# A two-layer token and channel mixer after attention: another order of parts, squares and turned rows in the transform between them

## The edit

The sine parts of a batch stand at places 1 and 2 of the five and the second cosine part at place 3. The first tile's sine product waits for three parts in place of four. `square_rows(1)` stands before the rounding of part 3 of batch 1 and `deviation(0)`, the root, before that of part 4, and both early weight groups are rounded behind them. The first two turns of normalised rows stand together behind `tokens(3)` in place of one behind `tokens(2)` and one behind `tokens(3)`; VectorE's orders of `normalise` and `rest_un` follow. The extra row of the second batch goes to bank 2 in place of bank 7, and turn 1 no longer waits until it is copied. `rest_spec(0, 4)` stands before `rest_fold(NH + 1)`, and `ch_tile(0)` behind two of the rest parts of `u` in place of four.

```diff
--- before.py
+++ after.py
@@ -387,15 +387,20 @@
         PARTS = 5
         EARLY, AHEAD = 2, 3
         UP_BANK = (6, 4, 5)
-        UN_AFTER = {2: (0,), 3: (1,), 4: (2, 3)}
+        ZERO_BANK = (7, 2)
+        UN_AFTER = {3: (0, 1), 4: (2, 3)}
         UN_NEXT = NF - TC
+
+        def part_of(i):
+
+            return ((0, 0), (0, 1), (1, 1), (1, 0), (2, 0))[i]
 
         def spec_part(b, i):
 
             o = bank[((0, 1, 6, 7, 0), (6, 2, 4, 7, 6))[b][i]]
             if i == PARTS - 1:
                 return o[0:1, 0:TOK], mid_hi[b][0:1], mid_lo[b][0:1]
-            d, cs = i // 2, i % 2
+            d, cs = part_of(i)
             return o[:, 0:(TOK, HALF_S)[cs]], spec_hi[b][cs][:, d], spec_lo[b][cs][:, d]
 
         def slot(t, mirror):
@@ -834,7 +839,7 @@
                     act.wait_ge(zero_mm, b + 1)
                     if b:
                         act.wait_ge(u2_done, 2)
-                    row = bank[7][0:1]
+                    row = bank[ZERO_BANK[b]][0:1]
                     nc.scalar.copy(mixed_zero[0:1, 0:HALF_D].rearrange("p (i e) -> p i e", e=2), by_freq(row[:, 0:HALF_D]))
                     nc.scalar.copy(mixed_zero[0:1, HALF_D:HALF_D + 1], row[:, HALF_D:HALF_D + 1])
                     nc.scalar.copy(mixed_zero[0:1, D - 1:HALF_D:-2], row[:, P:HALF_D])
@@ -886,12 +891,12 @@
             round_spec(1, 1)
             square_rows(0)
             round_spec(1, 2)
+            square_rows(1)
             round_spec(1, 3)
-            split_hi(act, first["mlp"])
+            deviation(0)
             round_spec(1, 4)
-            square_rows(1)
-            deviation(0)
-            split_hi(act, first["mlp"] + 1)
+            for f in range(EARLY):
+                split_hi(act, first["mlp"] + f)
             for t in range(2, B * NH):
                 copy_parts(t)
                 for m in UN_AFTER.get(t, ()):
@@ -1048,7 +1053,7 @@
                 if s == 0 and b == 1 or t == B * NS - 1:
                     bb = b - 1 if t < B * NS - 1 else b
                     for i in range(U_PARTS):
-                        if t == B * NS - 1 and i == ND:
+                        if t == B * NS - 1 and i == 2:
                             dve.wait_ge(mixed_mm, B * NS)
                             ch_tile(0)
                         src, at_u = u_part(i)
@@ -1143,8 +1148,8 @@
             rest_fold(NH)
             sum_tokens(NH + 2)
             rest_spec(0, 3)
+            rest_spec(0, 4)
             rest_fold(NH + 1)
-            rest_spec(0, 4)
             rest_fold(NH + 2)
             sum_rows(0)
             rest_spec(1, 0)
@@ -1152,12 +1157,12 @@
             sum_rows(1)
             for i in range(2, PARTS):
                 rest_spec(1, i)
-            normalise(0, 0)
-            normalise(0, 1)
             for m in range(TC):
+                normalise(0, m)
+                if m >= 2:
+                    rest_un(0, m - 2)
+            for m in range(2, TC):
                 rest_un(0, m)
-                if m < 2:
-                    normalise(0, m + 2)
             sum_rows(2)
             sum_rows(3)
 
@@ -1372,9 +1377,7 @@
                     pe.wait_ge(unlo_done, t)
                 elif t == 0:
                     pe.wait_ge(speclo_done, B * PARTS)
-                elif t == 1:
-                    pe.wait_ge(zero_done, B)
-                else:
+                elif t >= 2:
                     pe.wait_ge(unlo_done, t - 1)
                 for kt in range(ND):
                     last = pe.transpose(turn_bank(c, t)[:, kt * P:(kt + 1) * P], un_f[:, t % 2, kt * P:(kt + 1) * P], eye_f[:])
@@ -1429,14 +1432,14 @@
                 else:
                     pe.wait_ge(speclo_done, PARTS - 1)
                 for i in range(PARTS):
-                    if b == 0 and 1 <= i <= 3 and i != 1:
+                    if b == 0 and i in (2, 3):
                         pe.wait_ge(x2_done, 4 * ND)
                     if b and i == 3:
                         pe.wait_ge(zero_done, 1)
                     if i == PARTS - 1:
                         pe.wait_ge(speclo_done, PARTS * b + 1)
                     o, _, _ = spec_part(b, i)
-                    d, cs = i // 2, i % 2
+                    d, cs = part_of(i)
                     width_ = (TOK, HALF_S)[cs]
                     rows = slice(d * P, min((d + 1) * P, FOLD))
                     for kt in range(NH):
@@ -1456,7 +1459,7 @@
                 b, m = t // NH, t % NH
                 rows = slice(m * P, (m + 1) * P)
                 if m == 0:
-                    pe.wait_ge(speclo_done, PARTS * b + 4)
+                    pe.wait_ge(speclo_done, PARTS * b + 3)
                 if t == 1:
                     pe.wait_ge(both_done, NH + 2)
                     pe.wait_ge(x2_copied, NH + 2)
@@ -1480,7 +1483,7 @@
                     pe.wait_ge(cpart_done, t - 1)
                 cosine(cosine_bank(t)[:, 0:FREQ], rows).then_inc(c_mm, 1)
                 if m == 0:
-                    cosine(bank[7][0:1, 0:FREQ], slice(HALF_S, HALF_S + 1)).then_inc(zero_mm, 1)
+                    cosine(bank[ZERO_BANK[b]][0:1, 0:FREQ], slice(HALF_S, HALF_S + 1)).then_inc(zero_mm, 1)
 
             for kind, n in ORDER:
                 if kind == "ch":
```

## The computation

```python
# attention with sinks and a sliding window of 128: q, k, v (2, 8, 768, 64) -> x (2, 768, 512)
# block 1
theta = x @ w_theta
y = einsum('ts,bsd->btd', w_tok_r, x * cos(theta)) + einsum('ts,bsd->btd', w_tok_i, x * sin(theta))
u = x + y
x = u + maximum(u @ w_ch, 0.0)
# block 2
X = fft(fft(x, axis=1), axis=2)
u = x + real(X)
mu = mean(u, axis=-1); var = mean((u - mu) ** 2, axis=-1)
un = (u - mu) / sqrt(var + 1e-06)
out = u + maximum(un @ w_ch1, 0.0) @ w_ch2      # 512 -> 2048 -> 512
```

## Where the time went without the edit

| | before |
|---|---|
| time, median of 3 runs | 584.01 us (582.31 to 585.53) |
| the profiled execution: its own time, its span | 583.45 us, 581.7 us |
| TensorE busy | 566.3 us, 97% of the span |
| VectorE / ScalarE / GpSimd busy | 272.5 / 218.2 / 232.8 us |
| mean granted TensorE clock | 0.996 |
| chain that ended last, by engine | TensorE 77%, VectorE 11%, issue 4%, DMA 3%, ScalarE 2%, GpSimd 2% |

### One profiled run, no edit

The page is one execution under the profiler, slowest core; times in us unless marked ns, Lnnn a source line. Parts: engine busy times, 40 slices in busy tenths (PEclk is TensorE's granted clock), DMA queues, the critical chain, the costliest instruction groups (busy, mean ns, idle before and its releaser), DMA issues.

```text
span 581.7 us, 8720 instructions
## 1 busy us (share of the span) xinstructions
PE 566.3 (97%) x3401; PEld 468.0 (80%) x3401; DVE 272.5 (47%) x560; ACT 218.2 (38%) x525; POOL 232.8 (40%) x255
## 2 busy tenths in 40 slices
PE   7989999999999999999989999999999999999997
PEld 4767778888888889999758888888888888888885
DVE  6999979966575464454637510233101133111112
ACT  5888865635252245043566532321101111111010
POOL 7899998534334242832558754501000002000000
PEclk9999999999999999999989999999999999999999
DMA  8999011221000016000021442201000001000002
GB/s 197 271 223 272 4 56 49 63 89 36 2 2 0 2 46 195 31 0 1 2 70 39 115 138 77 68 1 72 1 0 1 1 1 54 20 0 1 0 1 73
DMA packets 10057, 33.10 MB, mean 57 GB/s; under 512 B 1424, under 2 KB 2064, under 8 KB 10000
## 3 DMA queue, kind: packets, MB, share of 16 engines
q1 hardware_dynamic: 9216, 30.58, 18.9%
q0 software_dynamic: 480, 1.57, 0.7%
q10 hardware_dynamic: 320, 0.39, 0.2%
HBM read 29.39 MB, written 3.15 MB: 56 GB/s over the span
## 4 chain that ended last, share of the span: by engine, by line
PE 77%; DVE 11%; issue 4%; DMA 3%; ACT 2%; POOL 2%; ACTq 0%; DVEq 0%; POOLq 0%
PE banks L1191 75%; DVE e_sb L940 3%; DMA stage<-dft_s 2%; DVE pt_own L968 2%; DVE pt_prev L969 1%; PE banks L1380 1%; PE banks L1279 1%; DMA q_in<-qT 1%; DVE wch_lo L346 1%; DVE cs_lo L346 0%; DVE u L1184 0%; POOL fold_f L651 0%; POOL fold_f L655 0%; ACTq L703 0%; DVE both L1068 0%
## 5 line engine op out<-in xcount | busy, mean ns | idle before, releaser
L1170 DVE SCALAR_TENSOR_TENSOR h_lo<-banks,h_hi 128x512 fp32r<-128x512 f32 x48 | 33.2, 691 | 187.6 <-ACT h_hi L908 187.6
L908 ACT ACTIVATE h_hi<-banks 128x512 fp32r<-128x512 f32 x48 | 28.7, 597 | 200.7 <-PE banks L1191 200.7
L1191 PE MATMUL banks<-w_hi,h_hi 128*128 128x512 f32 x192 | 75.7, 394 | 0.0
L1191 PE MATMUL banks<-un_hi,w_hi 128*128 128x512 f32 x192 | 75.2, 392 | 0.0
L1191 PE MATMUL banks<-un_lo,w_hi 128*128 128x512 f32 x192 | 75.0, 390 | 0.0
L1191 PE MATMUL banks<-w_lo,h_hi 128*128 128x512 f32 x192 | 74.9, 390 | 0.0
L1191 PE MATMUL banks<-un_hi,w_lo 128*128 128x512 f32 x192 | 74.8, 390 | 0.0
L1191 PE MATMUL banks<-w_hi,h_lo 128*128 128x512 f32 x192 | 74.8, 389 | 0.0
L340 POOL TENSOR_TENSOR w_lo<-stage_mlp,w_hi 128x512 fp32r<-128x512 f32 x32 | 41.6, 1323 | 34.3 <-ACT w_hi L326 34.3
L1191 PE MATMUL banks<-tok_hi,z_hi 128*128 128x512 f32 x192 | 50.3, 343 | 0.5 <-issue 0.5
L1191 PE MATMUL banks<-tok_lo,z_hi 128*128 128x512 f32 x192 | 50.0, 342 | 0.0
(11 more groups left out here) (174 smaller groups left out, 1157.5 us busy)
## 6 DMA issues: line engine op xcount, KB each, us to landing
stage_mlp<-w SPq DMA_DIRECT2D x16, 512.0 KB, 3.5
v_sb<-v SPq DMA_DIRECT2D x8, 576.0 KB, 21.1
stage<-w_tok SPq DMA_DIRECT2D x6, 768.0 KB, 5.1
k_in<-kT SPq DMA_DIRECT2D x14, 198.0 KB, 14.6
q_in<-qT SPq DMA_DIRECT2D x14, 192.0 KB, 16.0
stage<-dft_s SPq DMA_DIRECT2D x3, 768.0 KB, 4.4
out<-u SPq DMA_DIRECT2D x5, 256.0 KB, 2.0
stage<-w_theta SPq DMA_DIRECT2D x2, 512.0 KB, 10.9
```

What stands on the lines that cost most here:

```text
L908: nc.scalar.activation(h_hi[:, g % 3], bank[UP_BANK[g % 3]][:], ACT.Relu).then_inc(hhi_done, 1)
L1170: nc.vector.scalar_tensor_tensor(out=h_lo[:, g % 3], in0=bank[UP_BANK[g % 3]][:], scalar=0.0, in1=h_hi[:, g % 3].bitcast(F32), op0=ALU.max ...
L1191: return pe.matmul(o, lhsT, rhs, start=start, stop=stop, skip_group_check=True)
```

## Timing with the edit

Run time stayed within half a per cent, down by 0.42%.

The changed kernel takes 580.54 us (median of 20 runs, 578.97 to 582.28) against 582.83 us for the kernel before (20 runs, 580.84 to 587.68). The ratio is 0.9958, 95% interval 0.9947 to 0.9970: 0.42% faster, about 2.3 us. The profiled execution took 579.8 us with a span of 578.1 us, 3.6 us less than the span of before.

What follows compares the result with a forecast made beforehand. TensorE was taken as the limit, busy 97% of the span. Savings of 2.4 + 0.9 + 1.7 + 0.4 + 0.4 = 5.8 us, less 0.8 us for new short waits, gave 579.0 us, range 577.2 to 581.3.

Steps and rivals of the forecast that it cites:

- the start of the channel network: First product of the channel network on TensorE, at 311.19 us before, was to start near 306.2 us.
- The sum up to there: Savings on TensorE before the channel network: 2.4 + 0.9 + 1.7 + 0.4 + 0.4 = 5.8 us.
- new short waits: 0.8 us taken off the savings, as the table load delays a rounding and turns 2 and 3 closely follow their splits.
- that work behind that point would run as before: Behind the channel network's first product TensorE runs unchanged unless GpSimd is late; fourth weight group has about half a microsecond left.
- the strongest way to no gain: GpSimd limits the fourth weight group: TensorE stops 2 us or more, clock falls, giving back 2 + 1.7 us: 582.7 us.
- 1.7 us of clock: Behind the 2.4 us stop the granted clock was 0.51 for 3.5 us; without the stop 1.7 us comes back.
- A gain of over 0.5%: Whole kernel: faster by over 0.5% had chance 0.86, within 0.5% 0.12, slower 0.02.
- two moves for one wait: First normalised rows: squares and root about 2 us earlier and turn about 3 us later remove the 2.4 us wait.

## Review

### Why the prediction was right in its mechanism and too high in its size

**The main cause.** The kernel is faster because TensorE no longer stops for the first normalised rows (2.4 us, in profiled executions with a halved clock for about 3 us behind it) and for the copy of the extra row (0.9 us), and because a small stop of 0.5 us before a sine product went. It is faster by only 0.42% (582.83 to 580.54 us) because the fourth weight group then wasn't ready: a new stop of 1.9 us on GpSimd. With GpSimd's rests of that group made one step earlier the kernel took 577.82 us, 0.9926 of before, and the stop was gone; the same exchange in the kernel before gave 1.0013. With both moves against the 2.4 us put back, the stop was there again and the kernel took 581.10 us (0.9973).

**Right: the start of the channel network.** It was forecast at 306.2 us and came at 305.35 us, 5.84 us earlier than before; about 0.4 us of this lay ahead of the change already (the last rest of the token tables starts at 228.90 us against 229.32 us). So the sum up to there, 5.8 us less 0.8 us of new short waits, held: 2.4, 0.9, 0.7 and 0.5 us went, 0.5 and 0.2 us came, and the halved clock was gone from this execution.

**Wrong step: that work behind that point would run as before, with half a microsecond left on GpSimd.** The prediction priced a weight group at 2.52 us of GpSimd and counted about half a microsecond left before the fourth; TensorE stood 1.9 us. TensorE came 5.84 us earlier, and before only 0.36 us had been to spare, so GpSimd had to be 5.5 us earlier; it was 3.5 us earlier. All it had to give were its pauses, 5.1 us in all, and they were used up. Against them, it started 0.46 us later (295.46 against 295.00 us), since both early weight groups are now rounded behind the root, and its work grew by 1.2 us, from 21.7 us (295.0 to 321.9 us) to 22.9 us (295.0 to 318.4 us): the third weight group took 3.54 us in place of 2.52 us and the mixed rows before it 5.6 us in place of 4.8 us, while the last mixed rows took 0.6 us less. By these numbers, an estimate, a stop of some 0.9 us would have come with no longer work at all. The prediction did name GpSimd's lateness as the strongest way to no gain, at 2 us or more with a clock fall on top; the stop came with 1.9 us, the fall in neither of its two profiled executions. It should have stood in the sum, not beside it.

**Mis-sized: 1.7 us of clock, counted in full.** The profile of before showed the clock at 0.51 for 3.5 us behind the 2.4 us stop, and the sum took this for every execution. Of 40 executions of the kernel before, 13 had a mean granted clock of 1.00 for the whole span, so no such fall, with a median of 581.3 us; the other 27, some of whose falls may lie in the attention, had 583.0 us. So at most two thirds of the executions had this term, 1.1 us in the mean. What came back is less: by their mean granted clocks, these 40 lost 2.3 us each to the clock in the mean, and 32 executions of the changed kernel still lost 1.8 us, a difference of about 0.5 us with a wide scatter. With 4.5 - 2.6 = 1.9 us of stops saved that makes 2.4 us, and 2.3 us (1.7 to 3.1 by the interval) was measured. The 1.9 us include the 0.7 us wait in the channel step, which isn't shown to be the change's. The two profiled spans differ by 3.6 us because the one of before had the fall in full: 1.9 + 1.7 us.

**Open: whether the new stop brings falls.** A mean clock of 0.997 or less, a whole fall somewhere, was had by 25 of 40 executions of the kernel before, by 20 of 32 of the changed kernel, and by only 3 of 16 of three kernels that stop at neither place (fourth group first, alone or with one of the two moves put back). The attention is the same in all, so the stop of 1.9 us may bring a fall in executions that have no profile, as the prediction feared. But those 16 ran on a chip where the kernel before had 9 of 17, and the changed kernel's 12 on another; how often a fall stands exactly behind either stop isn't measured.

**Luck: the time came nearer than the gain.** The sum forecast a gain of 5.0 us, and 2.3 us was measured: about 1.9 us went in the stop and about 1.2 us in the clock, with some 0.4 us more than forecast on the way to the channel network. The time of 580.54 us lies within 577.2 to 581.3 us only because the start of 584.01 us, the median of three runs, was 1.2 us too high; twenty gave 582.83 us, and from there the same sum gives 577.8 us with an upper end of 580.1 us. A gain of over 0.5% had been given a chance of 0.86; the 0.42% that came (0.30% to 0.53%) had 0.12.

**Right without need: two moves for one wait.** The prediction let the earlier squares and root (about 2 us by its word; the table load came 5.0 us earlier) and the later turn remove the 2.4 us together. With the squares and root put back alone (fourth group first) the kernel took 578.10 us, with the turns put back alone 577.47 us, with neither put back 577.82 us; no difference among these is measured. With both put back it took 581.10 us, and the stop of 2.4 us returned. Either of the two is enough.

### What to carry to other kernels

When a stop of the busiest engine is taken away, every helper downstream has to be early by the same amount: list, for each thing that engine takes up in the next 10 to 20 us, when it was ready and when it was wanted, and count the smallest margin (here 0.36 us) against the gain. A helper's pauses can be used up, its work can't, and here that work got longer. Read a clock fall from more than one execution before its full price goes into a sum.

### What the runs showed of the hardware

Operations of GpSimd and VectorE took longer where their work met. The same means of 128x2 numbers took VectorE 0.17 us while GpSimd paused, 1.14 us beside GpSimd's rests and 0.97 us beside its mixed rows; GpSimd's pair of rests took 2.52 us or 3.54 us. Two lines of the changed kernel's timeline, the first within GpSimd's 3.54 us from 305.95 us and the second within its mixed rows of 1.57 us from 311.00 us, and then one of before:

```profile
306.61 1.14 DVE L1110 TENSOR_SCALAR less_mean<-u_sum 128x2 f32<-128x2 f32 x1
311.63 0.97 DVE L1110 TENSOR_SCALAR less_mean<-u_sum 128x2 f32<-128x2 f32 x1
```

```profile
312.14 0.17 DVE L1105 TENSOR_SCALAR less_mean<-u_sum 128x2 f32<-128x2 f32 x1
```

The Trainium skill, page "SBUF — State Buffer", section "Who interferes with whom", says that VectorE in a 2-port mode contends with GpSimd for a shared port pair, that the one which issues first has it for its whole instruction and that the other is blocked until then. The traces agree: the operation of 1.14 us ends at 307.75 us and the second half of GpSimd's pair begins at 307.68 us; the one of 0.97 us ends at 312.60 us and GpSimd's mixed rows at 312.57 us. No run here took one of the two engines out, and none shows the mode of these operations, so this is read from the timelines and not tested.

The stop of 2.4 us was followed by a granted clock near 0.5 (1.2 GHz) for about 3 us in all three profiled executions that had it; stops of 1.9 us, in two, were not. Four of the eight profiled executions, of four kernels, also had about 3.4 us at half clock before 20 us of the span, the changed kernel in one of its two.
